# A fused attention and two-FFN kernel: third chunk's values moved into the first tile, weight loads on another queue

### What is the reference?

```python
for t in range(S):                       # batch 4, heads 8, S = 768, D = 48
    state = alpha[:, :, t, :, None] * state + np.einsum('bhd,bhe->bhde', k[:, :, t], v[:, :, t])
    y[:, :, t] = np.einsum('bhd,bhde->bhe', q[:, :, t], state)
x = y.transpose(0, 2, 1, 3).reshape(B * S, H * D)
h = x @ w1_in;  x = (h * np.tanh(softplus(h))) @ w1_out
h = np.maximum(x @ w2_in, 0.0);  out = (h * h) @ w2_out
```

### Which lines change?

Only two chunks are now complete before the loop (`EARLY`); the third has its scan, scale, keys and scores there (`AHEAD`), and its values, state and input split at the regular places of the loop. Before the loop three of the sixteen `w_in` slices are split on VectorE and four on ScalarE in place of eight; the rest follow one in each iteration. Of the first two chunks' four moves, two are issued by ScalarE. All weight loads are issued by GpSimd, in the order of `PARTS`, and the load of the fourth chunk stands ahead of the second move. The clearing of `kept` stands ahead of the first scan.

```diff
-EARLY = 3
+EARLY, AHEAD = 2, 3
+FIRST_PARTS = ([(0, c) for c in range(3)] + [(i, c + 3 * (1 - i)) for c in range(5) for i in (1, 0)]
+               + [(1, c) for c in range(5, WCH)])
+PARTS = FIRST_PARTS + [(2 + i, c) for i in range(2) for c in range(WCH)]
...
@@ SyncE: move_y and the order before the loop
-                for half in range(2):
+                for half in range(1 if s < EARLY else 2):
...
-            load_weights(0, 0)
-            load_weights(0, 1)
             load_chunk(2)
             load_values(2)
             move_y(0)
-            load_weights(0, 2)
-            load_weights(0, 3)
+            load_chunk(3)
             move_y(1)
...
-            move_y(2)
-            load_chunk(3)
             load_values(3)
...
@@ TensorE
-            for s in range(EARLY):
+            for s in range(AHEAD):
                 att_scores(s)
                 att_keys(s)
-                att_values(s)
-                att_state(s)
+                if s < EARLY:
+                    att_values(s)
+                    att_state(s)
...
@@ ScalarE
+            def move_y(s):
+                for odd in range(2):
+                    act.wait_ge(y_ready[odd], s + 1)
+                rows, to = slice(HP, HP + HD), 2 * HD + HD // 3
+                act.dma_start(x_new[HD:2 * HD, s % 2, :, :], y[rows, s % 2, 0:KD * P]).then_inc(y_moved[s % 2], Q)
+                act.dma_start(x_new[to:to + HD // 3, s % 2, :, :], y[rows, s % 2, KD * P:W]).then_inc(y_moved[s % 2], Q)
...
             att_y(0, 1)
-            for m in range(4):
-                split_weights(0, m)
+            move_y(0)
+            split_weights(0, 0)
+            split_weights(0, 1)
             att_kk_tok(1)
+            split_weights(0, 2)
             att_y(1, 0)
             att_y(1, 1)
+            move_y(1)
             att_x(0)
             att_kk_tok(2)
-            for m in range(4, 6):
-                split_weights(0, m)
             att_x(1)
-            att_y(2, 0)
-            att_y(2, 1)
-            for m in range(6, 8):
-                split_weights(0, m)
+            split_weights(0, 3)
...
-                if it < 8:
-                    split_weights(0, 8 + it)
+                if it + 4 < MT:
+                    split_weights(0, it + 4)
...
-                if it == 2:
-                    att_x(2)
...
@@ VectorE
+            att_keep(0)
             dve.wait_ge(const_set, 3)
             att_scan(0)
             att_decay(0)
             att_scale(0)
-            att_keep(0)
...
             att_state(1)
-            att_keep(2)
-            att_mask(2)
             att_x(0)
-            for m in range(4):
-                split_weights(0, m)
+            split_weights(0, 0)
+            split_weights(0, 1)
             att_x(1)
-            att_state(2)
-            for m in range(4, 8):
-                split_weights(0, m)
+            split_weights(0, 2)
...
-                if it < 8:
-                    split_weights(0, 8 + it)
+                if it + 3 < MT:
+                    split_weights(0, it + 3)
...
-                if it == 2:
-                    att_x(2)
...
@@ GpSimd
+            pool.wait_ge(a_loaded[1], Q)
+            for use, c in PARTS[:2]:
+                load_weights(use, c)
+            pool.wait_ge(q_loaded[1], Q)
+            for use, c in PARTS[2:]:
+                load_weights(use, c)
```

More of the change, by code:

```diff
@@ L128, in build @@
         early = (Room(banks, bank_t, kk[:, :], qq[:, 0, :]),
-                 Room(acc_ps, acc_ps[2], h[:, 0, :], h[:, 1, :]),
-                 Room(banks, bank_t, kk[:, :], qq[:, 0, :]))
+                 Room(acc_ps, acc_ps[2], h[:, 0, :], h[:, 1, :]))
         rooms = [Room(banks, up_ps[1], kk[:, :], qq[:, i, :]) for i in range(2)]
@@ L140, in before @@
         def before(s):
-            return (0, 0, 1)[s] if s < EARLY else s
+            return (0, 0, 1)[s] if s < AHEAD else s
         def queries_before(s):
-            return before(s) if s <= EARLY else s - 1
+            return max(s - 1, 0)
         a_loaded, k_loaded, q_loaded, v_loaded = (
@@ L195, in stage_slot @@
         def stage_slot(use, m):
-            return (use * WCH + m // MPC) % STAGES
+            return PARTS.index((use, m // MPC)) % STAGES
         def stage_count(use, m):
-            return (use * WCH + m // MPC) // STAGES + 1
+            return PARTS.index((use, m // MPC)) // STAGES + 1
         def w_slices(use, m):
@@ L225, in move_y @@
                     sp.wait_ge(y_ready[odd], s + 1)
-                for half in range(2):
-                    rows = slice(half * HP, half * HP + HD)
+                for half in range(1 if s < EARLY else 2):
+                    rows, to = slice(half * HP, half * HP + HD), 2 * HD + half * HD // 3
                     sp.dma_start(x_new[half * HD:(half + 1) * HD, s % 2, :, :],
                                  y[rows, s % 2, 0:KD * P]).then_inc(y_moved[s % 2], Q)
-                    to = 2 * HD + half * HD // 3
                     sp.dma_start(x_new[to:to + HD // 3, s % 2, :, :],
                                  y[rows, s % 2, KD * P:W]).then_inc(y_moved[s % 2], Q)
[L234 to L247, removed]
             def load_mid(n):
@@ L271, in _ @@
             move_y(0)
-            load_weights(0, 2)
-            load_weights(0, 3)
+            load_chunk(3)
             move_y(1)
[L275 to L278, removed]
-            move_y(2)
-            load_chunk(3)
             load_values(3)
[L282 to L285, removed]
             load_chunk(4)
[L287 to L293, removed]
+            for s in range(5, CHUNKS + 3):
                 if s < CHUNKS:
                     load_chunk(s)
-                move_y(s - EARLY)
+                move_y(s - 3)
                 if s <= CHUNKS:
@@ L301, in _ @@
                     store_mid(s // 4 - 2)
-            for c in range(WCH):
-                load_weights(2, c)
             sp.wait_ge(inc_done, CHUNKS)
@@ L309, in _ @@
             store_mid(N1 - 2)
-            for c in range(WCH):
-                load_weights(3, c)
             store_mid(N1 - 1)
@@ L328, in att_keys @@
                 wait(pe, kktok_ready, before(s))
-                if s <= EARLY:
+                if s < AHEAD:
                     wait(pe, state_ready, before(s))
@@ L442, in _ @@
                     att_state(s, it)
-                if (s := chunk_at(it, SCORES)) is not None:
+                if (s := chunk_at(it, SCORES)) is not None and s >= AHEAD:
                     att_keys(s)
@@ L690, in _ @@
                     att_mask(s)
-                if (s := chunk_at(it, SCAN)) is not None:
+                if (s := chunk_at(it, SCAN)) is not None and s >= AHEAD:
                     att_scan(s)
-                if (s := chunk_at(it, SCALE)) is not None:
+                if (s := chunk_at(it, SCALE)) is not None and s >= AHEAD:
                     att_scale(s)
-                if it < 8:
-                    split_weights(0, 8 + it)
+                if it + 3 < MT:
+                    split_weights(0, it + 3)
                 if 0 < it <= MT:
@@ L714, in _, with load_weights @@
         def _(pool):
+            def load_weights(use, c):
+                j = PARTS.index((use, c))
+                if j >= STAGES:
+                    of, oc = PARTS[j - STAGES]
+                    pool.wait_ge(wlo_ready[of % 2], of // 2 * MT + (oc + 1) * MPC)
+                if use % 2 == 0:
+                    w = (w1_in, w2_in)[use // 2]
+                    src = w[:, c * MPC * P:(c + 1) * MPC * P].rearrange("(k p) f -> p k f", p=P)
+                    dst = stage[:, j % STAGES, :].rearrange("p (k f) -> p k f", k=KD)
+                else:
+                    w = (w1_out, w2_out)[use // 2]
+                    src = w[c * MPC * P:(c + 1) * MPC * P, :].rearrange("(m p) d -> p m d", p=P)
+                    dst = stage[:, j % STAGES, :].rearrange("p (m d) -> p m d", m=MPC)
+                pool.dma_start(dst, src).then_inc(stage_loaded[j % STAGES], Q)
             pool.memset(f_first[:, :, :], 0.0)
```

### Where does the old version spend its time?

The page is one execution under the profiler, slowest core; times in us unless marked ns, Lnnn a source line. Parts: engine busy times, 40 slices in busy tenths (PEclk is TensorE's granted clock), DMA queues, the critical chain, the costliest instruction groups (busy, mean ns, idle before and its releaser), DMA issues.

```text
span 898.2 us, 13295 instructions
## 1 busy us (share of the span) xinstructions
PE 886.0 (99%) x5340; PEld 743.5 (83%) x5340; DVE 395.7 (44%) x690; ACT 296.5 (33%) x595; POOL 2.0 (0%) x11
## 2 busy tenths in 40 slices
PE   6999999999999999999999999999999999999998
PEld 6899988888888888888888888888888888888886
DVE  7986664444444544422233354333343343343332
ACT  3643332223332322322333433322322322322322
POOL 0000000000000000000000000000000000000000
PEclk9999999999999999999999999999999999999999
DMA  7943332212112211104131300200100200000000
GB/s 229 300 142 115 100 90 55 84 56 89 53 57 60 98 54 54 53 10 132 53 124 35 93 31 1 71 0 1 71 1 1 70 1 1 36 0 1 36 1 35
DMA packets 34317, 55.97 MB, mean 62 GB/s; under 512 B 3920, under 2 KB 22608, under 8 KB 34256
## 3 DMA queue, kind: packets, MB, share of 16 engines
q1 hardware_dynamic: 34256, 55.13, 19.1%
HBM read 40.96 MB, written 9.44 MB: 56 GB/s over the span
## 4 chain that ended last, share of the span: by engine, by line
PE 96%; DVE 2%; issue 1%; DMA 1%; SPq 0%; ACT 0%; DVEq 0%
PE acc_ps L418 44%; PE up_ps L400 14%; PE up_ps L401 14%; PE up_ps L402 14%; PE bank_a L343 3%; PE bank_t L333 1%; PE bank_a L370 1%; PE bank_a L363 1%; PE up_ps L383 1%; PE bank_b L370 1%; DVE kk L566 0%; DMA x_new<-y 0%; DMA att_in<-alpha 0%; DVE win_lo L651 0%; DVE qq L589 0%
## 5 line engine op out<-in xcount | busy, mean ns | idle before, releaser
L418 PE MATMUL acc_ps<-g_hi,wout_hi 128*128 128x512 f32 (+1 forms) x624 | 235.2, 377 | 1.0 <-DVE wout_lo L651 1.0
L400 PE MATMUL up_ps<-x_hi,win_hi 128*128 128x512 f32 (+1 forms) x624 | 232.7, 373 | 0.6 <-DVE x_lo L623 0.6
L418 PE MATMUL acc_ps<-g_hi,wout_lo 128*128 128x512 f32 (+1 forms) x624 | 232.7, 373 | 0.0
L418 PE MATMUL acc_ps<-g_lo,wout_hi 128*128 128x512 f32 (+1 forms) x624 | 232.6, 373 | 0.0
L401 PE MATMUL up_ps<-x_lo,win_hi 128*128 128x512 f32 (+1 forms) x624 | 232.6, 373 | 0.0
L402 PE MATMUL up_ps<-x_hi,win_lo 128*128 128x512 f32 (+1 forms) x624 | 232.5, 373 | 0.0
L635 DVE TENSOR_TENSOR g_lo<-h,g_hi 128x512 fp32r<-128x512 f32 (+1 forms) x208 | 134.1, 645 | 109.3 <-ACT g_hi L486 109.2
L629 DVE TENSOR_TENSOR h<-h 128x512 f32<-128x512 f32 x96 | 66.4, 692 | 243.4 <-ACT h L491 243.4
L484 ACT ACTIVATE h<-up_ps 128x512 f32<-128x512 f32 (+1 forms) x112 | 60.0, 536 | 273.4 <-PE up_ps L402 269.8
L491 ACT ACTIVATE h<-up_ps 128x512 f32<-128x512 f32 x96 | 57.4, 598 | 262.9 <-PE up_ps L402 262.9
L418 PEld LDWEIGHTS acc_ps<-g_hi,wout_hi 128*128 128x128 f32 x624 | 117.4, 188 | 24.3 <-DVE wout_lo L651 1.4
(11 more groups left out here) (75 smaller groups left out, 494.2 us busy)
## 6 DMA issues: line engine op xcount, KB each, us to landing
att_in<-alpha SPq DMA_DIRECT2D x24, 258.5 KB, 2.8
att_in<-k SPq DMA_DIRECT2D x24, 256.0 KB, 3.1
att_in<-q SPq DMA_DIRECT2D x24, 256.0 KB, 3.5
stage<-w_in SPq DMA_DIRECT2D x16, 384.0 KB, 5.2
stage<-w_out SPq DMA_DIRECT2D x16, 384.0 KB, 3.8
att_in<-v SPq DMA_DIRECT2D x24, 192.0 KB, 2.7
att_in<-mid_dram SPq DMA_DIRECT2D x6, 768.0 KB, 5.6
mid_dram<-res SPq DMA_DIRECT2D x5, 768.0 KB, 4.0
```

Source lines behind the costliest of these rows:

```text
L400: pe.matmul(bank, win_hi[:, c, w], x_hi[:, c, cols], start=(c == 0), stop=False)
L418: last = pe.matmul(acc_ps[c][:, wide], a, b, start=(m == 0 and i == 0), stop=(m == MT - 1 and i == 2))
```

### How fast was the old version?

| | us |
|---|---|
| median of 3 runs | 900.63 (899.54 to 900.84) |
| profiled execution, own time | 899.95 |
| its span | 898.2 |
| TensorE matmul busy | 886.0 (99%) |
| VectorE busy | 395.7 (44%) |
| ScalarE busy | 296.5 (33%) |
| first matmul of the first layer | at 24.41 |

### What happened to the run time?

New time over old: 1.0076, so slower.

| | before | after |
|---|---|---|
| median of 4 runs, us | 900.09 (899.43 to 900.84) | 906.94 (906.82 to 907.03) |
| ratio, 95% interval | | 1.0076 (1.0058 to 1.0093) |
| profiled execution, own time, us | 899.95 | 907.01 |
| its span, us | 898.2 | 905.3 |
| first up matmul, us | 24.41 | 27.43 |

A forecast was written before the change was run, and what follows sets the result against it. TensorE, filled by the layers, was taken as the bound, so only the start counted. The sum -2.2 + 2.05 - 0.5 = -0.65, plus some tenths from clearing kept, made about 1.0 us gained: 899.6 us, range 897.8 to 901.4.

The forecast's parts named there:

- the third chunk's values and state: Between matmuls of the first tile: cost put at 2.05 us, as the fourth chunk's took there; 2.1 us in the old prologue.
- forecast of 1.0 us gained: Whole kernel: net gain of about 1.0 us, to 899.6 us; chance of faster 0.30, within 0.2% 0.56.
- the start: First up matmul, at 24.41 us before: expected near 22.2 us, 2.2 us gained.
- the waits for VectorE: TensorE's 1.0 us wait for wout_lo goes; some 0.5 us of waits return near the fourth iteration; -0.5 in the sum.
- the earlier clearing of kept: Clearing of kept taken off VectorE's chain: a gain of some tenths of a us.
- the landing: Second chunk's move: issued by near 18.6 us on two queues, 2.83 us to land, data there near 21.4 us.
- The strongest way to the other side: GpSimd's weight burst arrives late or slows small moves; ScalarE's waits delay kk_tok and y; three us end at 902.7; slower: 0.14.
- Only the start could change the end: After 80 us the trace shows no wait of TensorE, which the layers fill, so only the start matters.
- Most of the earlier start is given back: First tile: of 2.2 us gained at the start, 2.05 us go to the third chunk's values and state.

### Why was the prediction wrong?

**The main cause.** The time rose from 900.09 to 906.94 us because the second chunk's y, on its way from one place of SBUF to another, was caught behind loads that the same change had put in front of it. Its move took 8.25 us to land, where a move before took 1.9 to 2.9 us, so the first tile started at 27.43 us instead of 24.41. TensorE, idle for 6.71 us meanwhile, then ran at half its clock. With those loads kept out of the way the kernel took 901.78 us, so they cost 5.2 of the 6.85 us.

**The sum by the traces.** Up to the fourth chunk's scores on TensorE the changed kernel loses 44.84 - 37.82 = 7.02 us, and none after it. Of this, 3.02 us are the later first matmul (27.43 - 24.41). From the first matmul to those scores it takes 17.41 us, before 13.41: 4.00 us more. Of these the clock is 1.8 us: with idle matmuls that kept it at 1.00 in the same kernel, the stretch took 15.61 us. The other 2.2 us are in the main the third chunk's values and state, now between the matmuls of the first tile; they stand there from 41.56 to 43.61 us, 2.05 us, as the prediction had it. Against the forecast of 1.0 us gained, the start is 5.2 us off (22.2 us forecast), the clock 1.8 us, and the waits for VectorE and the earlier clearing of kept, which were to bring nearly 1 us, brought nothing that shows.

**Step that failed first: the landing.** The prediction took 2.83 us for the landing of the second move from the kernel before, and so had the data at 21.4 us. That figure is from a time, 28 to 30 us, when the DMA engines of the kernel before were 0.6 to 0.7 busy. The changed kernel issues seven weight loads of 384 KB between 7 and 12.5 us and 770 KB of the fourth chunk from 13.7 us, and the engines were full from 9 to 27 us. With three of the weight loads held until the move had landed, the landing took 4.75 us and the kernel 903.49 us; with the fourth chunk's load alone put back behind the move, the move was issued 1.1 us later, landed 1.8 us sooner, and the kernel took 904.27 us. With both, the landing took at most 2.9 us, x_hi no longer waited for the DMA, the first matmul stood at 22.30 us and the kernel took 901.78 us. So both groups of loads had a share, and the forecast of 22.2 us for the start was right once they were out of the way.

**A separate queue did not let the move pass.** ScalarE's queue carried only the small moves, and those landed as late as SyncE's. These are the DMA issues of the large pieces from 0 to 30 us, kernel after (count, KB each, median us to landing):

```profile
x_new<-y ACTq DMA_DIRECT2D x2, 72.0 KB, 6.9
x_new<-y SPq DMA_DIRECT2D x2, 72.0 KB, 6.8
```

The Trainium skill, page "DMA: Bandwidth & Descriptors", section "Queues, rings and completion order", says that the queues of SyncE and ScalarE are rings on the same 16 DMA engines, and that a completion counts only after every earlier write of that DMA engine, across its queues. This case's trace agrees: 6.9 us on the queue that carried nothing else. No run here tells this order of completions from a plain sharing of the engines.

**Step that was missing: the clock.** The prediction let TensorE wait until 22.2 us and put no price on it. In the changed kernel the granted clock fell to 0.50 (1.2 GHz) within the wait and stayed there into the first tile; with both groups of loads out of the way it fell too, to 0.60 on average of 20 to 25 us, although the wait was only 1.7 us. The first up matmuls then took 0.21 us apiece instead of 0.12. Idle matmuls in this wait and the one before it brought 901.78 down to 900.22 us with the loads out of the way, and 906.94 to 905.06 us in the changed kernel as it is. The Trainium skill, page "TensorE: Matmul & The Clock Gate", Part 1, says that the throttled state is the default and that activity releases it; the traces agree, since work without any use kept the clock at 1.00.

It is tempting to say that the third chunk's values and state, which filled that wait from 21.6 to 23.8 us in the kernel before, had kept the clock up there. That is not shown. With the loads out of the way the clock fell at 21.0 us, and up to there TensorE had done the same work as in the kernel before. Nor is the kernel before free of it: of its 27 executions measured beside the experiments, 19 had a mean granted clock of 0.994 to 0.998 and took 900.09 to 901.68 us, and only 8 had 0.999 or 1.000 and took 899.48 to 900.24 us. The profile that the prediction was read from is one of the latter kind.

**The strongest way to the other side named the right source and priced the wrong victim.** It saw that the burst of weight loads could come late or slow the small moves, but priced only ScalarE's wait for a late slice of the weights, 902.7 us in all, and did not name the fourth chunk's load. The weights were early: the changed kernel's trace shows ScalarE waiting 7.9 us for the two moves and, before the first up matmul, not at all for a weight load.

**What held.** Only the start could change the end: from the fourth chunk's scores to the end it is 860.4 or 860.5 us in both kernels and in the runs with the loads out of the way. Most of the earlier start is given back, as forecast: with the loads out of the way and the clock kept, the start is 2.1 us earlier, 2.2 us are paid in the first tile, and the time is 0.9997 times that of before (0.9987 to 1.0007). Of its ten executions, the eight with a mean clock of 0.999 or more have a median of 900.18 us; the kernel before has 899.85 us in its eight of that kind. So the idea of the change, without its two side effects, gains nothing. The 1.0 us expected for it was too much, because the waits for VectorE did not shrink: TensorE's 1.0 us for wout_lo became 0.6 us for wout_lo and 0.6 us for the third chunk's odd y.

**Left open.** Why the clock falls when it does is not settled: in the run with the fourth chunk's load alone put back, and in the one with 17 idle matmuls, it fell before 20 us, on the same TensorE work up to there as in the changed kernel, where it stayed at 1.00. Idle matmuls were not tried in the kernel before. The gain of the two-queue move and that of the earlier clearing of kept were not measured by themselves.

### What carries over to other kernels?

A small transfer on the critical path is priced by what is queued on the DMA engines when it is issued, not by what it took in the old trace: before loads are freed to start as early as they can, look at what will be in flight beside it, and hold back what isn't needed yet. Putting it on another queue did not take it past the backlog here. And a wait of TensorE can cost more than its length: look at the granted clock around it, in more than one execution, and count the half-speed matmuls behind it (some 21 here, for 1.8 us). Idle matmuls in the wait show what that part is worth.

### What did the runs show of the hardware?

- A move of 192 KB within SBUF, in four pieces on two queues, took 8.25 us to land with the engines full at some 350 GB/s, and it landed 3.4 us sooner when 1.2 MB were taken out of the traffic: close to 1.2 MB divided by 350 GB/s. With 770 KB more taken out it landed in at most 2.9 us.
- A load issued by GpSimd occupied that engine for 0.72 to 0.80 us for 384 KB, so seven in a row could be issued in 5.4 us.
- With three weight loads and the fourth chunk's load kept out of the way of that move, the granted clock fell at 21.0 us, 0.4 us into a wait of 1.7 us; in the profile of the kernel before it stayed at 1.00 with the same TensorE work up to there and a wait of 0.85 us. With idle matmuls in that wait and in the one before, it stayed at 1.00.
